# Swapping the halves of each chunk in a delta-rule scan: cross products with weights of 96 columns in place of 64

**Trace summary.** The page is one execution under the profiler, slowest core; times in us unless marked ns, Lnnn a source line. Parts: engine busy times, 40 slices in busy tenths (PEclk is TensorE's granted clock), DMA queues, the critical chain, the costliest instruction groups (busy, mean ns, idle before and its releaser), DMA issues.

```text
span 1232.2 us, 19944 instructions
## 1 busy us (share of the span) xinstructions
PE 1165.8 (95%) x6480; PEld 989.2 (80%) x6480; DVE 791.3 (64%) x1432; ACT 656.1 (53%) x1310; POOL 520.7 (42%) x649
## 2 busy tenths in 40 slices
PE   6877589999999889999999999989999999999998
PEld 5766578899999767888888888878888888888886
DVE  4799958886433489887878788886533333333332
ACT  6866523333333488777778787875433333333332
POOL 7976733333233178787877878760000000000000
PEclk9977779999999989999999999999999999999999
DMA  8976325343345140100101010314010100001000
GB/s 120 170 137 124 52 73 119 65 97 88 82 89 132 36 141 25 45 8 9 44 1 52 1 52 1 104 50 149 8 52 1 52 1 22 30 1 52 1 26 26
DMA packets 201711, 71.88 MB, mean 58 GB/s; under 512 B 165152, under 2 KB 190880, under 8 KB 201632
## 3 DMA queue, kind: packets, MB, share of 16 engines
q1 hardware_dynamic: 201632, 70.90, 24.7%
HBM read 48.86 MB, written 22.02 MB: 58 GB/s over the span
## 4 chain that ended last, share of the span: by engine, by line
PE 60%; DVE 3%; ACT 1%; issue 1%; ACTq 0%
PE ps_y L1078 10%; PE ps_y L1077 10%; PE ps_y L1079 10%; PE ps_h L1062 10%; PE ps_h L1063 10%; PE ps_h L1064 10%; DVE w_out_lo L1199 1%; DVE g_hi L1226 1%; DVE cubic L1211 0%; DVE w_in_lo L1196 0%; DVE g_lo L1241 0%; DVE ps_h L1233 0%; DVE ps_h L1217 0%; ACT w_in_hi L1100 0%; DVE x_lo L1205 0%
## 5 line engine op out<-in xcount | busy, mean ns | idle before, releaser
L1062 PE MATMUL ps_h<-x_hi,w_in_lo 128*128 128x512 f32 x576 | 226.6, 393 | 12.7 <-DVE g_lo L1241 5.9
L1063 PE MATMUL ps_h<-x_lo,w_in_hi 128*128 128x512 f32 x576 | 226.0, 392 | 0.0
L1064 PE MATMUL ps_h<-x_hi,w_in_hi 128*128 128x512 f32 x576 | 225.8, 392 | 0.0
L1077 PE MATMUL ps_y<-g_hi,w_out_lo 128*128 128x512 f32 x576 | 224.4, 390 | 0.1
L1078 PE MATMUL ps_y<-g_lo,w_out_hi 128*128 128x512 f32 x576 | 224.3, 389 | 0.0
L1079 PE MATMUL ps_y<-g_hi,w_out_hi 128*128 128x512 f32 x576 | 224.1, 389 | 0.0
L662 POOL TENSOR_TENSOR inv_diag<-inv_rows,own_block 128x128 f32<-128x128 f32 x192 | 86.3, 480 | 176.1 <-PE ps_z L705 156.5
L1252 DVE TENSOR_TENSOR q<-h_sq 128x512 f32<-128x512 f32 x96 | 66.3, 691 | 135.7 <-ACT h_sq L1141 134.1
L1062 PEld LDWEIGHTS ps_h<-x_hi,w_in_lo 128*128 128x128 f32 x576 | 109.2, 190 | 37.3 <-issue 7.3
L1148 ACT ACTIVATE g_hi<-q 128x512 fp32r<-128x512 f32 x96 | 60.7, 633 | 141.4 <-PE ps_y L1079 136.9
L1312 POOL TENSOR_TENSOR q<-den_part,b_h 128x512 f32<-128x512 f32 x96 | 125.1, 1303 | 8.2 <-POOL den_part L1305 0.2
(11 more groups left out here) (85 smaller groups left out, 2152.2 us busy)
## 6 DMA issues: line engine op xcount, KB each, us to landing
shared<-w_in SPq DMA_DIRECT2D x32, 192.0 KB, 4.2
shared<-w_out SPq DMA_DIRECT2D x32, 192.0 KB, 4.3
vkp<-k_in SPq DMA_DIRECT2D x12, 384.0 KB, 4.5
ktq<-q_in SPq DMA_DIRECT2D x12, 384.0 KB, 3.7
vkp<-v_in SPq DMA_DIRECT2D x12, 384.0 KB, 4.2
iq<-q_in SPq DMA_DIRECT2D x24, 192.0 KB, 2.9
x_first<-y_t SPq DMA_DIRECT2D x24, 192.0 KB, 2.4
shared<-x_first SPq DMA_DIRECT2D x6, 768.0 KB, 6.1
```

What stands on the lines that cost most here:

```text
L1062: pe.matmul(bank(n), lo, x_hi[:, slot, k, :], start=(k == 0), stop=False)
L1063: pe.matmul(bank(n), hi, x_lo[:, slot, k, :], start=False, stop=False)
L1064: mm = pe.matmul(bank(n), hi, x_hi[:, slot, k, :], start=False, stop=(k == KT - 1))
L1077: pe.matmul(ps_y[m][:, :], lo, g_hi[:, d, :], start=(f == 0), stop=False)
```

**Timings so far.**

| quantity | value |
|---|---|
| median of 3 runs (lowest, highest) | 1235.37 us (1234.56, 1235.65) |
| the profiled execution, its span | 1234.0 us, 1232.2 us |
| scan on TensorE | 157 to 425 us |
| busy in 340 to 420 us of the span: TensorE, VectorE, ScalarE, GpSimd | 80.0, 31.8, 26.6, 22.4 us |
| busy in 220 to 240 us: TensorE, VectorE, ScalarE, GpSimd | 19.65, 17.1, 6.6, 7.3 us |
| starts of L698's group in two neighbouring chunks | 383.59, 389.08 us |
| L698, L705: one matmul, one weight load (median) | 246, 137 ns |
| TensorE's waits of 157 to 420 us, all | 5.2 us |

**Task.**

```python
k_n = k / (norm(k) + 1e-6)
for t in range(S):
    kt, vt, bt = k_n[:, :, t], v[:, :, t], beta[:, :, t, None]
    y[:, :, t] = einsum('bhd,bhde->bhe', q[:, :, t], state)
    v_old = einsum('bhde,bhd->bhe', state, kt)
    state = state + bt[:, :, :, None] * einsum('bhd,bhe->bhde', kt, vt - v_old)
# x = y as 3072 tokens x 384
h = x @ w_in;  g = (a0 + a1*h + a2*h**2 + a3*h**3) / (1 + |b0|*|h| + |b1|*h**2 + 1e-6);  x = g @ w_out
h = x @ w_in2; g = max(h, 0)**2; out = g @ w_out2
```

**Modification.** The second half of each chunk moves to partitions 0 to 63 and the first half to partitions 64 to 127; the host's order of the inputs, the causal mask and the stores and loads of the cross blocks follow. The block between the halves now stands in partitions 64 to 127. Both cross products write partitions 0 to 95 in place of 64 to 127, with weights of 96 columns; the last 32 add zeros. The tile `cross` grows from 64 to 96 columns, and its memset with it. The small tile `b_abs` of the feed-forward layers is allocated earlier.

```diff
@@ store of the products of keys, first stage
-                    src = n_all[BL * h:BL * h + BL, half, :, P // 2 + BL * h:P // 2 + BL * h + BL]
+                    src = n_all[P // 2 + BL * h:P // 2 + BL * h + BL, half, :, BL * h:BL * h + BL]
@@ mask of the first stage
-                half, h = s // 2, s % 2
+                half, h = 1 - s // 2, s % 2
@@ scan
+    WIDE = H2 + BL
-        cross = sb("cross", [P, 2 * LOADS, PAIRS, H2])
+        cross = sb("cross", [P, 2 * LOADS, PAIRS, WIDE])
...
-                    sp.dma_start(cross[at:at + BL, two, :, at:at + BL],
+                    sp.dma_start(cross[H2 + at:H2 + at + BL, two, :, at:at + BL],
...
-                    mm = pe.matmul(ps_c[H2:P, p, :], cross[:, c % (2 * LOADS), p, :], z32[:, p, :],
+                    mm = pe.matmul(ps_c[0:WIDE, p, :], cross[:, c % (2 * LOADS), p, :], z32[:, p, :],
...
-                    mm = pe.matmul(ps_z[c % 2][H2:P, p, :], inv_diag[:, c % 2, p, H2:P], neg_cross[:, p, :],
+                    mm = pe.matmul(ps_z[c % 2][0:WIDE, p, :], inv_diag[:, c % 2, p, 0:WIDE], neg_cross[:, p, :],
...
-                act.activation(neg_cross[H2:P, :, :], ps_c[H2:P], ACT.Copy, scale=-1.0).then_inc(cross_ready, 1)
+                act.activation(neg_cross[0:H2, :, :], ps_c[0:H2], ACT.Copy, scale=-1.0).then_inc(cross_ready, 1)
@@ feed-forward layers: b_abs moves into the inputs' class
-        b_abs = sb("b_abs", [P, 2])
+        self.b_abs = ctx.enter_context(nc.sbuf_tensor("b_abs", [P, 2], F32))
@@ host
-        x = x.reshape(B, PAIRS, 2, NC, 2, C // 2, -1).transpose(0, 3, 4, 2, 5, 1, 6)
+        x = x.reshape(B, PAIRS, 2, NC, 2, C // 2, -1)[:, :, :, :, ::-1].transpose(0, 3, 4, 2, 5, 1, 6)
```

More of the change, by code:

```diff
@@ L932, in build_moe_pair @@
     W_AHEAD = 3
-    w_raw, x_raw, y_tile, ab = inputs.w_raw, inputs.x_raw, inputs.y_tile, inputs.ab
+    w_raw, x_raw, y_tile, ab, b_abs = inputs.w_raw, inputs.x_raw, inputs.y_tile, inputs.ab, inputs.b_abs
     w_loaded, x_loaded, ab_loaded = inputs.w_loaded, inputs.x_loaded, inputs.ab_loaded
```

**After the run.** New time over old: 0.982, so faster.

The changed kernel takes 1213.12 us (1211.6 to 1213.86, 4 runs) against 1235.26 us (1234.56 to 1235.65, 4 runs): a ratio of 0.982, 95% interval 0.9803 to 0.9837.

What follows compares the result with a forecast made beforehand. TensorE's own sequence bounds the scan: 0.71 us of borders less 0.25 for wider weights nets 0.46 us a chunk, 13 us over 28 chunks, together 15 with the hindered ones, less 0.7 for the memset: 1221 us, range 1214 to 1227.

Steps and rivals of the forecast that it cites:

- the price of the wider weights: Both cross groups, 16 passes a chunk, load 96 columns for 64: about 0.015 us more a pass, 0.25 us a chunk.
- what VectorE's loop takes back: While VectorE inverts, a 5.4 us loop lets 16 to 20 chunks gain only 0.1 us each, four round starts nothing.
- the 64-wide output at partition 64: Cause assumed for the gaps at the narrow groups' borders in the scan, where the next load doesn't run ahead; not a wait.
- the four borders: Gaps at the narrow groups' edges in each scan chunk vanish: four of 0.18 us, 0.71 us per chunk.
- first sum: Net 0.46 us per chunk, 5.49 to about 5.03 us; 48 chunks would give 22 us, not all arriving.
- The memset: Ahead of the scan's first loads, the wider cross tile makes it 1.5 times 1.34 us: 0.7 us lost.
- The strongest way to a slower kernel: Gaps belong to operands or group handover and stay with 96 columns: 48 times 0.25 plus memset, 1248 us; slower, chance 0.04.

**Why the gain was larger than forecast.**

The forecast was 1221 us, a gain of 14 us; measured were 1213.1 us and 22.1. The direction was right, and so was the mechanism in the main: stops of TensorE at the edges of the narrow groups vanish. Two terms of the sum were mis-sized: the price of the wider weights, and what VectorE's loop takes back. (The scan takes one chunk a step. An interval is the time from the start of one chunk's first cross product to the next's: 47 in all, and VectorE still inverts in the first 20.)

**The main cause of the gain.** TensorE paces the scan, and in the kernel before it stopped for about 0.17 us each time it went from a matmul with 64 weight columns to a wider one or back, four times a chunk. The change makes every product wider than 64 columns and these four stops vanish: a chunk falls from 5.49 to 4.90 us. With both products cut back to 64 columns and everything else of the change left in, the kernel took 1235.8 us again, the time of before (ratio 0.9999, 0.9986 to 1.0011). With one of them cut back it took 1221.6 us and 5.20 us a chunk. Interleaving the first cross product with the product behind it, so that the width changed four more times, cost the old kernel 0.63 us a chunk. The same interleaving left that stretch in the new one, where all widths are 96, as long as it was (1.45 and 1.44 us); the 0.10 us that its chunk grew stands before the second cross product.

**The cause of the gaps was put partly wrong.** The forecast took "the 64-wide output at partition 64". Only the width counts: 64 columns at partition 0 had the same gaps, and 65 columns had none (4.87 us a chunk). The Trainium skill, "TensorEngine Tiling (Array Packing)", Tiling Modes, says: "Changing tiling mode (not just tile) drains the TensorE", and lists 128x64 among the modes. If a product with 64 weight columns runs in that mode, which the page doesn't say, its rule makes a gap at each change of width at either partition, and the traces agree: 5.49 us a chunk at both. The page gives no time for the drain; the gaps here are 0.16 to 0.18 us. That they are such a drain isn't shown; the runs show that they go with the change of width.

**The size of the four borders was right.** Forecast 0.71 us a chunk. Chunk against chunk gives 5.49 - 4.90 = 0.59 net, and with 0.10 for the wider weights 0.69. One reading behind it was loose: no gap between a 96-column product and a 128-column one was credited to the product behind the first cross group, whose neighbour there is 64 wide; the row that shows it is the group of 96 columns that follows 128 columns after 0.89 us = 8 x 0.111.

**The price of the wider weights was mis-sized.** The forecast charged 0.015 us a pass, 0.25 a chunk, from the distance between 64-column and other 96-column loads (0.079 and 0.094 us). But those 96-column loads belong to products that move 112 columns, the cross products move 96. The spacing came out at 0.085 us, a price of 16 x 0.006 = 0.10 us a chunk. The trace of before held a nearer row, the transposes, with 96 weight columns and 96 moving (one pass each, not two):

```profile
342.35 0.39 PEld L742 LDWEIGHTS ps_s<-ident,state_t 96*96 96x96 f32 x4
```

One such load took 0.126 us, so the spacing is (0.39 - 0.126) / 3 = 0.088 us, and by it the price would have been 0.14 us a chunk. With 65 columns it was 0.083 to 0.085 and with 128 columns 0.111 us. So an unhindered chunk gained 0.59 us and not 0.46. The last 27 intervals gained 15.5 us, where 12.9 was forecast for 28 (a little under 27 x 0.59, because the two that end a batch gained 0.47 each).

**VectorE's loop was over-priced.** While VectorE still inverts, the next chunk's z_diag can't come before the slot, state_t behind it, TensorE's transposes and the second cross product. The forecast let these chunks gain 0.1 us each, and nothing where a round starts, 2 us together. The loop is real: TensorE now waits for state_t there, moving the last two subtractions of a slot behind state_t brought the kernel to 1207.7 us, and with the slots emptied (part of the inverse left out) the change is worth 27.4 us instead of 22.1, from single runs. But it was sized at 5.4 us from one chunk whose slot is among the longest. That chunk came to 5.32 us, others to between 4.9 and 5.4. Four of the intervals 3 to 20 were longer than 5.5 us before; three of these gained 0.1 to 0.2 us and one 0.8. The first 20 intervals gained 5.7 us, not 2. The two terms make 2.6 + 3.7 = 6.3 us of the 8 us that were missed. The forecast's first sum, 48 chunks that all gain 0.46 us, 22 us in all, agrees with the measured gain by luck: the free chunks gained more than that and the hindered ones less.

**The memset was not seen in the time.** It is 0.64 us longer, as forecast. Whether the end feels it stays open: with the wide tile alone the ratio was 0.9995 (0.9985 to 1.0005), which holds both zero and 0.6 us. The remaining 1 to 2 us are of the size by which the first stage and the feed-forward layers differ from one execution to the next (802.5 to 806.8 us for the latter).

**The strongest way to a slower kernel**, gaps that belong to operands or to the handover and stay with 96 columns (1248 us), fell: no gap stayed, at 65, 96 or 128 columns.

**What to carry to other kernels.**

Where TensorE paces a stretch, look at the distance between the last weight load of a group and the first of the next; a step there that the spacing within the groups doesn't explain, at each change between products of 64 columns and wider ones, is removed by padding the narrow ones with zero columns, or by ordering the products so that the width changes less often. Price the padding by a row with the same number of moving columns, and take an output that starts at partition 0, for which the halves may have to trade places: 128 columns in the old order lost nearly all of the gain (1234.95 us in one run, a chunk of 5.32 us). When TensorE gets faster, sum the loop through each engine that was busy beside it over several chunks, not over the worst one; its idle time just before a late wait is a place to move work to.

**What the runs showed of the hardware beyond that.**

- At the full granted clock, the spacing of fp32 passes followed the larger of weight columns and moving columns, 0.84 to 0.89 ns a column: 0.083 and 0.085 us for 65 and 96 weight columns with 96 moving, 0.094 to 0.097 for 96 with 112 moving, 0.111 for 128 with 96 moving. Between 65 and 96 weight columns the weights were nearly free.
- A group with 64 columns spaced its loads at 0.079 us, hardly closer than the 0.083 of 65 columns. So the narrow form saved 0.006 us a pass against 96 columns and cost 0.17 us at each end.
- The granted clock over 152 to 158 us of the span, where TensorE begins the scan, was 0.50 (1.2 GHz) in every profiled execution, and it rose to 1.00 (2.4 GHz) at different times. In the changed kernel it was 0.50 over 158 to 164 us and still 0.61 over 164 to 170 us, and the first two intervals took 12.51 us; in the profiled execution with 65 columns it was 0.59 and then 1.00, and they took 9.77. TensorE had been busy for much the same time before, 2.88 and 2.44 us of 152 to 158 us, and 4.85 us of 158 to 164 us in both. Such a difference of 2.7 us lies within the spread of one kernel's runs (1208.25 to 1213.11 us with 65 columns).
